# Zeros through TensorE ahead of the data, seven adjacent rows in one load, and three idle products ahead of two waits

## What was changed

Five things are changed. Before the first tile's sum is there, TensorE multiplies zeros (26 pairs of 512 columns, begun when the first softmax is done) in place of 18 pairs of 64 columns of the identity and 5 pairs of 512 columns of the first weights; VectorE sets the zeros, and three more pairs follow the turns of the first tile. ScalarE computes one exponential on a zero before its two loads. The first tile's own rows and the three rows before them come in one load for each part of the partitions, where two loads brought them; the far three rows go half to ScalarE's queue and half to SyncE's. The first tile's taps are taken in another order on VectorE and GpSimd, and the 24 later splits of weights are listed one or two steps later (the last four stay). In the third cycle three products of the lower half that nobody reads precede each of the two waits for `g_ready`.

```diff
--- before.py
+++ after.py
@@ -39,12 +39,12 @@
 ATT_GEN = 2
 ATT_X = 17
 SIXTH = 1.0 / 6.0
-WARM_COLD = 18
-WARM_WIDE = 5
-
-
-FIRST_TAPS = [6, 4, 3, 1]
-FIRST_POOL_TAPS = [5, 2, 0]
+WARM_PAIRS = 26
+WARM_AGAIN = 3
+
+
+FIRST_TAPS = [6, 3, 2, 1]
+FIRST_POOL_TAPS = [5, 4, 0]
 TAP_ORDER = [(0, False), (1, False), (2, False), (1, True), (3, False), (2, True), (4, False), (3, True),
              (5, False), (4, True), (6, False), (5, True), (6, True), (6, True)]
@@ -161,7 +161,6 @@
         conv_second = acc[0][:, 2 * cols - tile_rows * d_model:2 * cols]
         x_own = sem("x_own")
-        x_near = sem("x_near")
         x_loaded = sem("x_loaded")
         x_cleared = sem("x_cleared")
         gen_loaded = sem("gen_loaded")
@@ -169,6 +168,7 @@
         stage_out_loaded = [sem(f"stage_out_loaded{i}") for i in range(2)]
         stage_hi = sem("stage_hi")
         stage_lo = sem("stage_lo")
+        zeros_ready = sem("zeros_ready")
         id_zero = sem("id_zero")
         id_ready = sem("id_ready")
         tap_pool = sem("tap_pool")
@@ -214,8 +214,8 @@
-        cut_step = dict(zip(range(8, 8 * chunks), (0, 1, 2, 3, 4, 5, 6, 7, 9, 11, 13, 15, 16, 17, 18, 19,
-                                                   20, 21, 22, 23, 34, 36, 38, 40)))
+        cut_step = dict(zip(range(8, 8 * chunks), (2, 3, 4, 5, 6, 7, 8, 9, 11, 13, 15, 16, 17, 18, 19, 20,
+                                                   21, 22, 23, 24, 34, 36, 38, 40)))
         def cuts_at(step):
             return [n for n, at in cut_step.items() if at == step]
@@ -266,6 +266,11 @@
         halo_parts = [(s + first, s + last) for s in starts for first, last in ((1, 49), (49, per_batch))]
+
+        def rows_before(first, last, back):
+
+            at = x.rearrange("b s d -> (b s) d")[first * rows - back:last * rows - back, :]
+            return at.rearrange("(p r) d -> p r d", r=rows)
         def x_loads(t):
             if isinstance(t, int) and t == 0:
@@ -303,30 +308,36 @@
                 sp.dma_start(gen[:, :], gen_rows[:, bass.ds(t * tile_rows, tile_rows), :].rearrange("p r k -> p (r k)")
                              ).then_inc(gen_loaded, 16)
-            def load_x_first(t):
+            def load_x_first():
+
+                near = halo // 2
+                for first, last in halo_parts:
+                    sp.dma_start(x_tile[first:last, near:, :], rows_before(first, last, halo - near)[:, 0:tile_rows + halo - near, :]
+                                 ).then_inc(x_own, 16)
+                for s in starts:
+                    sp.dma_start(x_tile[s:s + 1, halo:, :], x_rows[s:s + 1, 0:tile_rows, :]).then_inc(x_own, 16)
+                for first, last in halo_parts[1::2]:
+                    sp.dma_start(x_tile[first:last, 0:near, :], rows_before(first, last, halo)[:, 0:near, :]
+                                 ).then_inc(x_loaded, 16)
+
+            def load_x_second(t):
                 ahead = max(0, halo - t * tile_rows)
-                if t:
-                    sp.wait_ge(tap_pool, 4)
-                    sp.wait_ge(att, (t - 1) * ATT_OPS + ATT_X)
+                sp.wait_ge(tap_pool, 4)
+                sp.wait_ge(att, (t - 1) * ATT_OPS + ATT_X)
                 sp.dma_start(x_tile[:, ahead:, :], x_rows[:, t * tile_rows + ahead - halo:(t + 1) * tile_rows, :]
-                             ).then_inc(x_loaded if t else x_own, 16)
-                if not t:
-                    for first, last in halo_parts:
-                        sp.dma_start(x_tile[first:last, halo // 2:halo, :], x_rows[first - 1:last - 1, rows - halo // 2:rows, :]
-                                     ).then_inc(x_near, 16)
-                    return
+                             ).then_inc(x_loaded, 16)
                 for s in starts:
                     sp.dma_start(x_tile[s + 1:s + per_batch, 0:ahead, :],
                                  x_rows[s:s + per_batch - 1, rows - ahead:rows, :]).then_inc(x_loaded, 16)
             load_gen(0)
-            load_x_first(0)
+            load_x_first()
             load_chunk(0)
             load_chunk(1)
             load_gen(1)
             load_chunk(2)
-            load_x_first(1)
+            load_x_second(1)
             load_chunk(3)
             load_chunk(4)
             load_gen(2)
@@ -361,6 +372,10 @@
                 w = slice(at * P, (at + 1) * P)
                 hi_done, lo_done, lo_parts, hi_parts = ((x_hi_ready, x_ready, 3, 4) if layer == 0
                                                         else (y_hi_ready, y_ready, 2, 3))
+                if part == 0 and isinstance(c, int) and c == 2:
+
+                    for _ in range(3):
+                        nc.tensor.matmul(acc_main[1][:, :], in_hi[lower, 0, 0:P], feed_hi[1][lower, :], start=True, stop=True)
                 if part == 0 and not (isinstance(c, int) and c < 2):
                     pe.wait_ge(g_ready, 2 * c + f % 2 - 3)
                 if part == 4 and isinstance(c, int) and c == 0:
@@ -604,22 +619,15 @@
                 return {8: (lambda: z_ready_to_turn(t), lambda: turn_begin(z_block, 1),
                             lambda: turn_half_done(n), lambda: turn_end(z_block, 1, z_turned))}.get
-            def warm(half, bank, n, weight, moving):
-                return nc.tensor.matmul(bank[:, 0:n], weight[half], moving[half], start=True, stop=True)
-
-            def warm_wide(pairs):
+            def warm(pairs):
+
                 for _ in range(pairs):
-                    warm(lower, acc_main[1], cols, in_hi[:, 0, 0:P], in_hi[:, 0, 0:cols])
-                    warm(upper, acc_tail[1], cols, in_hi[:, 0, 0:P], in_hi[:, 0, 0:cols])
-
-
-
-            pe.wait_ge(id_ready, 1)
-            for _ in range(WARM_COLD):
-                warm(lower, acc_main[1], tail, identity[:, :], identity[:, 0:tail])
-                warm(upper, acc_tail[1], tail, identity[:, :], identity[:, 0:tail])
-            pe.wait_ge(stage_hi, 1)
-            warm_wide(WARM_WIDE)
+                    for half, bank in ((lower, acc_main[1]), (upper, acc_tail[1])):
+                        nc.tensor.matmul(bank[:, :], g_hi[half, 0, 0:P], g_hi[half, 0, :], start=True, stop=True)
+
+            pe.wait_ge(zeros_ready, 1)
+            pe.wait_ge(att, 6)
+            warm(WARM_PAIRS)
             pe.wait_ge(att, ATT_OPS - 1)
             for j in range(tile_rows):
                 turn = nc.tensor.transpose(turned_first[:, j * P:(j + 1) * P], x_block(j), identity[:, :])
@@ -628,6 +636,7 @@
             for j in range(2):
                 turn = nc.tensor.transpose(turned_tail_first[:, j * P:(j + 1) * P], x_block(tile_rows + j), identity[:, :])
             turn.then_inc(x_turned, 2)
+            warm(WARM_AGAIN)
             phase(0, 0, 0, 1, 1, None, x_turns(1, 0), 0)
             pe.wait_ge(stage_lo, 4 * chunks)
             phase(steps // 2, 0, 1, 0, 0, (0, 1, 0, 1))
@@ -789,8 +798,10 @@
-            for first, last in halo_parts:
-                nc.scalar.dma_start(x_tile[first:last, 0:halo // 2, :], x_rows[first - 1:last - 1, rows - halo:rows - halo // 2, :]
+            act.wait_ge(zeros_ready, 1)
+            nc.scalar.activation(o_tile[:, 0, 0:1], g_hi[:, 0, 0:1].bitcast(F32), ACT.Exp)
+            for first, last in halo_parts[0::2]:
+                nc.scalar.dma_start(x_tile[first:last, 0:halo // 2, :], rows_before(first, last, halo)[:, 0:halo // 2, :]
                                     ).then_inc(x_loaded, 16)
             soften(0)
             move_soft(0, soft_first)
@@ -972,17 +983,17 @@
                 dve.wait_ge(att, 6)
                 dve.wait_ge(x_cleared, len(starts))
-                dve.wait_ge(x_own, 16)
+                dve.wait_ge(x_own, 16 * (len(halo_parts) + len(starts)))
                 multiply(total, own, soft[:, :])
                 dve.wait_ge(soft_moved, 1)
-                dve.wait_ge(x_near, 16 * len(halo_parts))
                 multiply(product[0], others[0], soft_first)
-                multiply(product[1], others[1], soft_first)
                 dve.wait_ge(att, 8)
                 add(product[0])
                 dve.wait_ge(x_loaded, x_loads(0))
+                multiply(product[1], others[1], soft_first)
+                dve.wait_ge(att, 9)
+                multiply(product[0], others[2], soft_first)
                 dve.wait_ge(att, 10)
-                multiply(product[0], others[2], soft_first)
                 add(product[1])
                 dve.wait_ge(att, 12)
                 add(product[0])
@@ -1085,6 +1096,7 @@
                 return (11 + f,) if f < 9 else ()
+            nc.vector.memset(g_hi[:, 0, :].bitcast(F32), 0.0).then_inc(zeros_ready, 1)
             convolve(0, range(6))
             first_sum()
             for part in range(3):
@@ -1187,17 +1199,16 @@
                                     base=0, pattern=[[-1, P]], channel_multiplier=1).then_inc(id_ready, 1)
             pool.wait_ge(att, 6)
-            pool.wait_ge(x_own, 16)
-            pool.wait_ge(x_near, 16 * len(halo_parts))
```

(3 more changed lines are left out.)

## The program it belongs to

```python
def _attn_ref(x, weight_gen):
    w = np.exp(weight_gen - np.max(weight_gen, axis=-1, keepdims=True))
    w = w / (np.sum(w, axis=-1, keepdims=True) + 1e-09)
    x_pad = np.concatenate([np.zeros((B, K - 1, D), dtype=np.float32), x], axis=1)
    x_unf = x_pad[:, np.arange(S)[:, None] + np.arange(K)[None, :], :].reshape(B, S, K, H, D // H)
    return np.einsum('bshk,bskhg->bshg', w, x_unf).reshape(B, S, D)

def _moe_ref(x, w_in, w_out):
    h = x @ w_in
    return np.where(h > 0.0, h, np.exp(np.minimum(h, 0.0)) - 1.0) @ w_out

def _moe2_ref(x, w_in, w_out):
    h = x @ w_in
    return (h * np.clip(h + 3.0, 0.0, 6.0) / 6.0) @ w_out

# reference = _moe2_ref(_moe_ref(_attn_ref(x, weight_gen).reshape(B * S, D), ...), ...)
```

## Baseline

| what | us |
|---|---|
| median of 3 runs | 1183.36 (1183.21 to 1183.54) |
| the profiled execution's own time | 1184.32 |
| its span in the trace | 1182.8 |
| TensorE busy with products | 1168.9 (99% of the span) |
| VectorE busy | 855.3 (72%) |
| ScalarE busy | 751.6 (64%) |
| GpSimd busy | 726.9 (61%) |

### Its profile

The page is one execution under the profiler, slowest core; times in us unless marked ns, Lnnn a source line. Parts: engine busy times, 40 slices in busy tenths (PEclk is TensorE's granted clock), DMA queues, the critical chain, the costliest instruction groups (busy, mean ns, idle before and its releaser), DMA issues.

```text
span 1182.8 us, 27618 instructions
## 1 busy us (share of the span) xinstructions
PE 1168.9 (99%) x10162; PEld 1081.9 (91%) x10162; DVE 855.3 (72%) x1199; ACT 751.6 (64%) x1299; POOL 726.9 (61%) x555
## 2 busy tenths in 40 slices
PE   7999999999999999999999999999999999999998
PEld 6877888899998998889899998999999999899997
DVE  6778586886868769587795868868687795876443
ACT  4876665657566576666656666565665756666564
POOL 7787666565655656556565655656556565565554
PEclk9999999999999999999999999999999999999999
DMA  7321001000010101000010000100001010000000
GB/s 195 104 67 35 1 18 35 18 33 0 17 33 17 33 0 41 10 17 33 11 40 0 17 33 17 33 0 17 33 17 33 0 47 3 13 0 14 2 1 28
DMA packets 15783, 31.62 MB, mean 27 GB/s; under 512 B 1550, under 2 KB 9868, under 8 KB 15752
## 3 DMA queue, kind: packets, MB, share of 16 engines
q1 hardware_dynamic: 15564, 30.90, 8.1%
q10 hardware_dynamic: 188, 0.29, 0.1%
HBM read 24.89 MB, written 6.29 MB: 26 GB/s over the span
## 4 chain that ended last, share of the span: by engine, by line
PE 93%; POOL 3%; DVE 2%; ACT 1%; DMA 0%; issue 0%; SPq 0%; DVEq 0%; ACTq 0%
PE h L376 30%; PE acc L428 20%; PE h L396 13%; PE acc L409 13%; PE acc L438 9%; PE acc L418 6%; POOL g_lo L1176 2%; PE acc L477 1%; PE acc L481 0%; POOL in_lo L1170 0%; ACT g_hi L712 0%; DMA x_tile<-in_x 0%; DVE g_full L1011 0%; DVE h L971 0%; POOL out_lo L1170 0%
## 5 line engine op out<-in xcount | busy, mean ns | idle before, releaser
L1176 POOL TENSOR_TENSOR g_lo<-g_full,g_hi 128x512 fp32r<-128x512 f32 x511 | 685.5, 1342 | 442.2 <-ACT g_hi L712 441.8
L712 ACT ACTIVATE g_hi<-g_full 128x512 fp32r<-128x512 f32 x512 | 322.7, 630 | 108.1 <-PE acc L438 100.3
L1015 DVE SCALAR_TENSOR_TENSOR g_full<-pre,h 128x512 f32<-128x512 f32 x256 | 174.2, 681 | 137.1 <-ACT pre L699 137.0
L1002 DVE TENSOR_SCALAR pre<-h 128x512 f32<-128x512 f32 x240 | 165.8, 691 | 143.0 <-PE h L396 141.8
L696 ACT ACTIVATE pre<-pre 128x512 f32<-128x512 f32 x240 | 151.9, 633 | 168.8 <-DVE pre L1002 166.8
L699 ACT ACTIVATE pre<-h 128x512 f32<-128x512 f32 x256 | 153.5, 600 | 128.9 <-PE h L396 125.8
L376 PE MATMUL h<-feed_hi,in_lo 64*128 64x512 f32 x512 | 204.3, 399 | 1.8 <-DVE g_full L1011 1.4
L396 PE MATMUL h<-feed_hi,in_lo 64*128 64x512 f32 x512 | 203.9, 398 | 0.0
L409 PE MATMUL acc<-g_lo,out_tail 64*128 64x512 f32 x508 | 200.2, 394 | 2.2 <-POOL g_lo L1176 2.2
L396 PE MATMUL h<-feed_tail,in_tail_hi 64*128 64x512 f32 x512 | 201.7, 394 | 0.0
L418 PE MATMUL acc<-g_lo,out_tail 64*128 64x512 f32 x508 | 201.5, 397 | 0.0
(11 more groups left out here) (132 smaller groups left out, 3294.1 us busy)
## 6 DMA issues: line engine op xcount, KB each, us to landing
x_tile<-in_x SPq DMA_DIRECT2D x14, 960.0 KB
result<-o_tile SPq DMA_DIRECT2D x16, 384.0 KB, 2.3
stage_out<-in_moe_w_out SPq DMA_DIRECT2D x8, 384.0 KB, 4.2
stage_in<-in_moe_w_in SPq DMA_DIRECT2D x8, 256.0 KB, 2.8
gen<-in_weight_gen SPq DMA_DIRECT2D x16, 112.0 KB, 2.3
stage_tail<-in_moe_w_in SPq DMA_DIRECT2D x16, 64.0 KB, 2.9
stage_tail<-in_moe_w_in SPq DMA_DIRECT2D x8, 128.0 KB, 3.5
x_tile<-in_x SPq DMA_DIRECT2D x1, 768.0 KB
```

Source lines behind the costliest of these rows:

```text
L712: nc.scalar.activation(g_hi[:, f % RING, :], g_full[:, f % RING, :], ACT.Copy).then_inc(hi_ready, 1)
L1002: nc.vector.tensor_scalar(pre[:, f % RING, :], h_bank[f % RING][:, :], 0.0, None, ALU.min).then_inc(min_ready, 1)
L1015: nc.vector.scalar_tensor_tensor(out=g_full[:, slot, :], in0=pre[:, slot, :], scalar=1.0, in1=h_bank[slot][:, :], op0=ALU.min, op1=ALU.mul ...
L1176: nc.gpsimd.tensor_tensor(g_lo[:, slot, :], g_full[:, slot, :], g_hi[:, slot, :].bitcast(F32), ALU.subtract).then_inc(lo_ready, 1)
```

## Timing with the edit

About level: a run takes 0.22% more time than it did.

The changed kernel takes 1185.98 us (median of 22 runs, 1184.73 to 1187.48), the kernel before in the same runs 1183.40 (1181.43 to 1184.84): a ratio of 1.0022, with an interval of 1.0016 to 1.0028. It is slower by 2.6 us. The profiled execution took 1186.81 us, with a span of 1185.0.

A forecast was written before the change was run, and what follows sets the result against it. TensorE, busy 99% of the span, was taken to bound the kernel outside its slow opening. The terms 2.5 + 0.8 - 0.5 gave 2.8 us gained, so 1180.6 us, with a range of 1178.6 to 1182.6.

The forecast's parts named there:

- VectorE's sum ends about 0.5 us later: First tile's taps: the first tap (0.91 us) now needs all seven rows, so the sum ends about 0.5 us later.
- with the zeros the clock is up before the first useful product: Opening products on TensorE: 0.39 us each instead of 0.62, first bank of h about 2 us earlier, some 1.5 arriving.
- nothing later gives the gain back, since TensorE bounds the rest: After the opening: the whole 2.8 us gained was to remain in the time.
- the later splits and the shorter first chain win 1 us of the 2.5: Splits between the first two g_lo (ScalarE 0.52, GpSimd 1.24 us) leave; with faster products, second g_lo about 2.5 us earlier.
- the idle products win 0.8 us by holding the clock behind the third cycle: Stretch from 26 to 32 us: holding 2.4 GHz returns up to 1.7 us, counted as 0.8; cost at most 0.2.
- The strongest way to the other side: Opening: clock low through the zeros, turns pushed back some 2 us, time 1185.8 us; slower by over 0.2% had chance 0.10.
- the first term: Opening on TensorE: faster first products and later splits together bring the second g_lo about 2.5 us earlier.
- the two terms of that side: TensorE's gains: 2.5 us in the opening up to the second g_lo, and 0.8 from idle products behind the third cycle.

## Review

### Why the prediction was wrong

The main cause: the rows of the first tile come late, and because they are late the clock falls before the useful products begin. VectorE's first tap starts at 9.11 us instead of 6.32, and the sum and with it TensorE's turns come 2.23 us later (17.48 against 15.25). With the combined load and its order of taps alone put into the kernel before, the time rose from 1183.77 to 1185.57 us.

The two costs can be priced apart in kernels that load the second tile's rows ahead of chunk 2 of the weights, so that nothing waits for those. With late first rows and 26 pairs of zeros such a kernel took 1185.97 us (the kernel before: 1183.17). With 40 pairs, which hold the clock up to the turns, and nothing else changed it took 1182.90 (1182.95). With the first rows on time (the old loads, and the exponential behind ScalarE's loads), where 26 pairs reach the turns, it took 1180.76 (1183.17). So late rows cost about 2.4 us (the two kernels differ besides in the number of pairs and the order of taps), and the low clock that they bring about some 2.8 more (2.2 by the ratios of means). As the second rows are loaded in the change, neither repair shows by itself: a second wait for rows takes the time away from any faster opening.

- Forecast: VectorE's sum ends about 0.5 us later, "even with an earlier landing" of the load. This is the step that failed first. The 0.5 is 0.91 for the tap that now comes behind the load, less some 0.4 for rows that land earlier than at 7.67 us. The tap was sized about right; the landing was not earlier. The kernel before had one tap done by the time it waited at 7.67 us for the near rows; the change makes all seven rows a condition of the first tap, and they were there at 9.1, 1.44 us later. The rest of the 2.23, 0.8 us, is the tap. Two parts of the change delay the rows, each by itself. With the combined load alone the first tap began at 8.46 us. With the old loads but ScalarE's exponential ahead of its loads the second tap began at 9.17 us; with the exponential behind them, at 7.80. With the exponential ahead, ScalarE issued its far rows from 1.45 to 3.43 us instead of 0.74 to 2.72, so that more of them ran beside SyncE's near ones (issued from 1.68 to 3.47 us); that this is what held the near rows up is inferred from the two times. The Trainium skill, "DMA: Bandwidth & Descriptors", section "Issuing engines are not separate DMA queues", says that loads of different engines run on the same 16 DMA engines and interleave; these two runs agree (9.17 against 7.80 us).
- Forecast: with the zeros the clock is up before the first useful product. The clock did rise, but the zeros were over at 13.98 us, and TensorE idled 3.50 us until the late turns. The granted clock then was 0.50 (1.2 GHz) from 17.1 to 27.3 us, the first products took 0.63 us as before, and the three pairs behind the turns, at this clock, took 1.65 us (0.98 with 40 pairs), so that the first product came 2.92 us behind the start of the turns instead of 1.89. The Trainium skill, "TensorE: Matmul & The Clock Gate", section "What's actually happening", says that the throttled clock is the default and activity releases it; the fall behind 3.50 us of idle time agrees, while the rise came only behind nearly 10 us of work. With 40 pairs in place of 26 the clock stayed up and the first products took 0.39 us.
- Forecast: nothing later gives the gain back, since TensorE bounds the rest. This failed too, unseen in the changed kernel itself. With 40 pairs the time stayed at 1186.19 us (1183.77 before): VectorE waited 3.55 us for the second tile's rows, whose load stands in SyncE's order behind chunk 2 of the weights, which waits until GpSimd has split chunk 0, which comes behind GpSimd's taps, which wait for the first rows. TensorE stood still meanwhile and its clock fell again. With the load of the second rows moved ahead of chunk 2, the same kernel took 1182.90 us against 1182.95. Even with first rows on time the wait, with the low clock behind it, took everything: 1185.29 us against 1182.95, and 1180.76 against 1183.17 once the second rows came first.
- Forecast: the later splits and the shorter first chain win 1 us of the 2.5. The mechanism holds and is smaller: from the first g_lo to the second it is 1.91 us instead of 2.49, so 0.6 us.
- Forecast: the idle products win 0.8 us by holding the clock behind the third cycle. The clock is up there, but without them it is as well (1.00 from 26 to 32 us), and the time was 2.4 us above the kernel before without them, 2.6 with them. The low clock that they were to repair (0.72 from 26 to 32 us) isn't in every execution: with only the second rows' load moved, the profile of the kernel before has 1.00 there too, and that kernel took 1183.29 us (1183.17). Nor did a low clock cost the kernel before anything that its times show: 34 of its executions with a mean granted clock of 1.000 took 1183.40 us on average, 21 with 0.997 took 1183.19 (where in the span it fell in those isn't known). No gain of the idle products was measured.
- The strongest way to the other side that was named gave nearly the measured time (1185.8 us) by another mechanism, and so by coincidence: zeros at the low clock that push the turns back. The zeros took 8.31 us and were over long before the turns.

On TensorE's side the first term was of the right size, but only in a kernel in which both tiles' rows come in time: there the second g_lo came at 24.65 us instead of 27.31, 2.66 us earlier against a forecast of 2.5. Of the 3.3 us that the two terms of that side forecast together (the 0.5 lost belongs to the new load, which that kernel doesn't have) 2.4 were measured. What was missed is that the opening is a chain of loads, and that the load was taken as faster because it was one and not two, with no row that showed it.

### What to carry to other kernels

Before counting a gain of a faster engine in an opening, follow each load to its issue: what it waits for, what stands ahead of it in its queue, and which in-order engine stops at it; a gain ends where the next load lands. Products that only hold the clock have to reach near enough to the first useful one (here a gap of 2.05 us, with the old loads back, left the clock up, and behind one of 3.50 it had fallen), so they are to be sized after the data's arrival has been measured, not before. A load that is merged so that one wait covers more bytes takes away work that was done while the rest was under way (here one tap, 0.97 us).

### What the runs showed of the hardware

With the combined load, of 5,376 contiguous bytes for each partition, under way, the DMA engines moved 171, 209 and 142 GB/s in the three microseconds from 4 to 7 us, where with loads of 3,072 and 2,304 bytes they had moved 332, 257 and 233, at about the same DMA share (0.92 to 1.13 against 1.00 to 1.07). The combined load alone in the kernel before gave 230, 199 and 121; the old loads with the exponential ahead of ScalarE's gave 271, 207 and 205, and with it behind them 327, 242 and 255. Why it went slower was not tried: the pieces became larger, but the tile's own rows also went from one load over 128 partitions to loads over 48 and 15, and the far rows were divided between two queues.

Once fallen, the clock stayed at 0.50 for 10.2 us in the changed kernel, although TensorE was busy for 4.52 of the 5 us from 17 to 22 and for all 4 from 22 to 26; where it fell behind the wait for the second rows (with 40 pairs of zeros, and with the old loads and the exponential behind them), it stayed so for 6.8 us. In the kernel before it came up 4.7 us after the first product.
